# One ScalarE copy over two PSUM banks for all five transposed blocks of a probability tile

## The edit

The two banks turn_a and turn_b become halves of one PSUM tensor. ScalarE waits until all five blocks are transposed and copies them, 128x640, in one instruction. VectorE's copy, its semaphore and every wait on it are gone; TensorE waits for the one copy before it transposes the next tile.

```diff
@@ -183,8 +183,8 @@
 
 
         rows_ps = top.enter_context(nc.psum_tensor("rows_ps", [P, 2, 2, 512], F32))
-        turn_a = top.enter_context(nc.psum_tensor("turn_a", [P, 512], F32))
-        turn_b = top.enter_context(nc.psum_tensor("turn_b", [P, 512], F32))
+        turn_ps = top.enter_context(nc.psum_tensor("turn_ps", [P, 1024], F32))
+        turn_a, turn_b = turn_ps[:, 0:512], turn_ps[:, 512:1024]
         bank_c = top.enter_context(nc.psum_tensor("bank_c", [P, 512], F32))
         bank_d = top.enter_context(nc.psum_tensor("bank_d", [P, 512], F32))
         qk_bank, x_bank = bank_c, bank_d
@@ -203,7 +203,7 @@
         qk_turned, qk_copied = sem("qk_turned"), sem("qk_copied")
         scored, maxed, thresholded = sem("scored"), sem("maxed"), sem("thresholded")
         exped, masked, eps_added, inverted = sem("exped"), sem("masked"), sem("eps_added"), sem("inverted")
-        normed, turned, a_copied, b_copied = sem("normed"), sem("turned"), sem("a_copied"), sem("b_copied")
+        normed, turned, a_copied = sem("normed"), sem("turned"), sem("a_copied")
         x_summed, x_copied = sem("x_summed"), sem("x_copied")
         x_stored = [sem("x_stored0"), sem("x_stored1")]
         stage_loaded = [sem(f"stage_loaded{i}") for i in range(RING)]
@@ -723,15 +723,8 @@
                 need(dve, eps_added, TILES, d, m // 2 + 1)
                 dve.reciprocal(row_inv[:, c:c + 2], row_sum_eps[:, c:c + 2]).then_inc(inverted, 1)
 
-            def copy_b(d, m):
-                need(dve, x_summed, 2 * GROUPS, d, summed_before(m))
-                need(dve, turned, 2 * BODY, d, 2 * m + 2)
-                dve.tensor_copy(p_at(m, BLOCKS_A, NB), turned_as(m, turn_b, NB - BLOCKS_A)).then_inc(b_copied, 1)
-
             def slot(d, m):
                 if m % 2 == 0:
-                    if tile_lives(d, m - TURN_LAG):
-                        copy_b(d, m - TURN_LAG)
                     if tile_lives(d, m - 2):
                         sum_eps(d, m - 2)
                     if tile_lives(d, m):
@@ -753,7 +744,7 @@
                     slot(d, m)
 
             bodies(dve, BODIES1, body)
-            for m in range(TURN_LAG):
+            for m in range(2):
                 slot(BODIES1, m)
 
 
@@ -868,8 +859,8 @@
 
             def copy_a(d, m):
                 need(act, x_summed, 2 * GROUPS, d, summed_before(m))
-                need(act, turned, 2 * BODY, d, 2 * m + 1)
-                act.activation(p_at(m, 0, BLOCKS_A), turned_as(m, turn_a, BLOCKS_A), ACT.Copy).then_inc(a_copied, 1)
+                need(act, turned, 2 * BODY, d, 2 * m + 2)
+                act.activation(p_at(m, 0, NB), turned_as(m, turn_ps, NB), ACT.Copy).then_inc(a_copied, 1)
 
             def copy_qk(d, e, i):
                 u, bank = unit_of(d, e, i)
@@ -1125,7 +1116,6 @@
                 for b in range(BLOCKS_A):
                     ins = pe.transpose(turn_a[:, P * b:P * b + P], probs[:, m % PR, P * b:P * b + P], ident[:, :])
                 ins.then_inc(turned, 1)
-                need(pe, b_copied, BODY, d, m)
                 for b in range(BLOCKS_A, NB):
                     at = P * (b - BLOCKS_A)
                     ins = pe.transpose(turn_b[:, at:at + P], probs[:, m % PR, P * b:P * b + P], ident[:, :])
@@ -1137,7 +1127,6 @@
                 e = pair % 2
                 if b0 == 0:
                     need(pe, a_copied, BODY, d, m + 1)
-                    need(pe, b_copied, BODY, d, m + 1)
                     need(pe, v_loaded[e], 32, d, 32 * (pair // 2 + 1))
                     need(pe, x_copied, 2 * GROUPS, d, GROUPS * pair + g + 1)
                 n = WIDE if g else 2 * P
@@ -1222,7 +1211,6 @@
                     pe.wait_ge(wo_lo, f + 1)
                     if f == 0:
                         pe.wait_ge(a_copied, TILES * PAIRS)
-                        pe.wait_ge(b_copied, TILES * PAIRS)
                         pe.wait_ge(x_copied, GROUPS * PAIRS + 1)
                         pe.wait_ge(qk_copied, UNITS * PAIRS)
                 for t in range(KT):
```

## What the kernel has to compute

```python
scores = scale * np.matmul(q, k.transpose(0, 1, 3, 2))
thresh = np.max(scores, axis=-1, keepdims=True) - tau
scores = np.where(scores >= thresh, scores, -1000000000.0)
scores = scores - np.max(scores, axis=-1, keepdims=True)
attn = np.exp(scores)
attn = attn / (np.sum(attn, axis=-1, keepdims=True) + 1e-09)
return np.matmul(attn, v).astype(np.float32)
...
x = _moe_ref(x=x, **moe_kwargs)
return _moe2_ref(x=x, **moe2_kwargs)
```

## The kernel as it stood

| what | value |
|---|---|
| median of 3 runs | 940.85 us (939.75 to 941.4) |
| the profiled execution's own time, and its span | 941.59 us, 939.8 us |
| busy over the span | TensorE 97%, VectorE 51%, GpSimd 51%, ScalarE 44% |
| TensorE's granted clock over the span | 0.999 of full speed |
| L872, ScalarE copy of turn_a, 128x512, 30 to 335 us | x141, 598 ns mean, 84.3 us busy |
| L729, VectorE copy of turn_b, 128x128, 30 to 335 us | x141, 285 ns mean, 40.1 us busy |
| L898, ScalarE exponential, 128x576, 30 to 335 us | x138, 742 ns mean |
| L1126, TensorE transposes into turn_a, share of the chain that ended last | 7% |

### Profiler output for the unedited kernel

One profiled execution on the slowest core, in us unless ns is written; L12 is line 12 of the kernel. 1 busy time (PEld: TensorE's weight loads), 2 busy tenths in 40 slices (PEclk: granted clock), 3 DMA queues, 4 the chain that ended last, 5 costly groups with the idle time before them and its releaser, 6 DMA issues.

```text
span 939.8 us, 18038 instructions
## 1 busy us (share of the span) xinstructions
PE 915.5 (97%) x5600; PEld 817.2 (87%) x5600; DVE 479.7 (51%) x1108; ACT 417.2 (44%) x758; POOL 479.6 (51%) x729
## 2 busy tenths in 40 slices
PE   4999999999999899999999999999999999999998
PEld 4877877877777699999999999999999888888886
DVE  5888888888888443322322322322324544444443
ACT  3777777787777543322322222222223422222221
POOL 6887887888875486333233233232752333333320
PEclk9999999999999999999999999999999999999999
DMA  4434544454343010010100100100231211111101
GB/s 121 136 104 136 141 113 124 121 137 132 101 119 110 19 42 17 1 51 17 35 18 17 34 17 18 33 17 22 89 101 45 68 45 45 45 45 45 45 23 34
DMA packets 67542, 60.68 MB, mean 65 GB/s; under 512 B 14128, under 2 KB 59184, under 8 KB 67504
## 3 DMA queue, kind: packets, MB, share of 16 engines
q1 hardware_dynamic: 53936, 46.03, 17.7%
q10 hardware_dynamic: 13568, 14.16, 4.6%
HBM read 36.18 MB, written 14.16 MB: 54 GB/s over the span
## 4 chain that ended last, share of the span: by engine, by line
PE 95%; ACT 2%; DVE 1%; issue 1%; SPq 0%; DMA 0%; POOL 0%; ACTq 0%; POOLq 0%; DVEq 0%
PE rows_ps L1211 21%; PE rows_ps L1267 10%; PE bank_d L1146 9%; PE rows_ps L1163 9%; PE turn_a L1126 7%; PE turn_a L1231 5%; PE turn_b L1231 5%; PE bank_c L1231 5%; PE bank_d L1231 5%; PE bank_d L1289 5%; PE bank_c L1289 5%; PE bank_c L1116 2%; PE turn_b L1131 2%; PE turn_a L1277 1%; PE turn_b L1277 1%
## 5 line engine op out<-in xcount | busy, mean ns | idle before, releaser
L463 POOL TENSOR_TENSOR act_l<-gate,act_h 128x384 fp32r<-128x384 f32 x96 | 97.2, 1012 | 224.1 <-ACT act_h L991 224.1
L1211 PE MATMUL rows_ps<-x_parts,wi_h 128*128 128x384 f32 x768 | 210.7, 334 | 0.0
L771 DVE TENSOR_TENSOR gate<-rows_ps,half_relu 128x384 f32<-128x384 f32 x96 | 53.6, 558 | 274.3 <-ACT half_relu L987 274.3
L1211 PEld LDWEIGHTS rows_ps<-x_parts,wi_h 128*128 128x128 f32 x768 | 140.1, 188 | 0.9 <-issue 0.9
L1211 PE MATMUL rows_ps<-x_parts,wi_l 128*128 128x384 f32 x384 | 128.3, 334 | 0.0
L711 DVE SCALAR_TENSOR_TENSOR probs<-rows_ps,thresh,probs 128x576 f32<-128x576 f32 x144 | 117.5, 816 | 18.7 <-ACT probs L898 18.1
L898 ACT ACTIVATE probs<-rows_ps,row_max 128x576 f32<-128x576 f32 x144 | 106.9, 742 | 34.8 <-DVE row_max L705 33.1
L987 ACT ACTIVATE half_relu<-rows_ps,halves 128x384 f32<-128x384 f32 x96 | 55.8, 581 | 147.5 <-PE rows_ps L1211 147.4
L1163 PE MATMUL rows_ps<-k_t,q_t 128*128 128x288 f32 x640 | 115.5, 315 | 3.8 <-DVE q_t L693 2.3
L705 DVE TENSOR_REDUCE row_max<-rows_ps 128x1 f32<-128x576 f32 x144 | 107.9, 752 | 21.8 <-PE rows_ps L1163 17.7
L503 POOL TENSOR_SCALAR probs<-probs,row_inv 128x576 f32<-128x576 f32 x144 | 107.4, 746 | 2.8 <-issue 1.5
(11 more groups left out here) (139 smaller groups left out, 1861.2 us busy)
## 6 DMA issues: line engine op xcount, KB each, us to landing
q_t<-q_t SPq DMA_DIRECT2D x30, 320.0 KB, 4.4
stage<-in_moe_w_in SPq DMA_DIRECT2D x24, 256.0 KB, 3.0
q_raw<-in_q SPq DMA_DIRECT2D x16, 256.0 KB, 2.6
k_raw<-in_k SPq DMA_DIRECT2D x16, 256.0 KB, 2.6
v_raw<-in_v SPq DMA_DIRECT2D x16, 256.0 KB, 2.7
wo_raw<-in_moe_w_out SPq DMA_DIRECT2D x8, 512.0 KB, 3.9
y_raw<-x_scratch SPq DMA_DIRECT2D x16, 256.0 KB, 2.8
out<-y_out ACTq DMA_DIRECT2D x16, 256.0 KB, 2.3
```

Source lines behind the costliest of these rows:

```text
L463: pool.tensor_tensor(dst, src, rounded.bitcast(F32), ALU.subtract).then_inc(done, 1)
L1211: ins = pe.matmul(rows_ps[:, 0, m % 2, 0:CH], w[:, t, P * f:P * f + P], x[:, e, t, :], start=(i == 0), stop=(i == len(jobs) - 1))
```

## Expected

The prediction took TensorE to bound the kernel where the change acts. It added 2.0 us for 10 longer waits and 0.2 us for the drain to 940.85 us, giving 943.0 us, range 941.0 to 945.5 us.

## Measured

Change in run time: +0.27%.

The kernel with the change took 943.27 us (median of 7 runs, 941.81 to 945.18) against 940.85 us before: a ratio of 1.0027, 95% interval 1.0017 to 1.0036. In a second set of runs it took 943.74 us (9 runs) against 941.23 us, ratio 1.0028 (1.0018 to 1.0038). It is slower by a little over a quarter of a per cent.

The account below looks back on a forecast made before the run.

Parts of the forecast that it names:

- What bounds the stage: Attention stage: TensorE bounds it, busy 39.33 of 40 us; removing VectorE's copy, some 41 us over 144 tiles, counts nothing.
- The size of one wait: Two tiles transposed with nothing between: ScalarE's copy starts 0.07 to 0.1 us later, runs 0.11 us longer, together 0.2 us.
- Every added wait is lost in full: Attention stage: TensorE's 10 waits for ScalarE's copy each add 0.2 us to the kernel's time, 2.0 us.
- The drain: Where the attention stage drains: 0.2 us added, since exponentials queue behind ScalarE's longer copies.
- The start of the stage: Start of attention: no term of its own; its waits fall under the 10 waits at 0.2 us each.
- The sum: Whole kernel: 940.85 us before plus 2.2 us, about 943.0 us.
- The rival: Attention's short score waits, start and drain: freed VectorE masks earlier, saving more than copies add, about 940.0 us; no separate chance.

## Looking back

### Why the prediction was right, and which of its steps were not

The prediction said 943.0 us (941.0 to 945.5) and "slower" as the likeliest; 943.27 was measured. The main cause is the one it named: the change puts VectorE's copy, which TensorE hardly waited for, on ScalarE, which TensorE does wait for. Where one body of the attention loop ends and the next begins (below: an edge), two tiles are transposed with nothing between. There TensorE's wait for ScalarE's copy was 0.67 us before and 0.89 after, and its waits for that copy over the attention stage grew from 6.6 to 8.9 us.

- **What bounds the stage: right.** TensorE was busy 39.33 of 40 us before and 39.12 after. Taking 3 us of each 40 from VectorE bought almost nothing: with a 280 ns dummy operation put back on VectorE, a loop body was 37.72 us long against 37.68, and the kernel took 944.11 us against 943.74.
- **The size of one wait: right, and for both reasons given.** It was put at 0.07 to 0.1 us for the later start plus 0.11 for the columns. With the start of the copy delayed alone, and its columns as before, the wait was 0.78 us and the kernel took 942.37 us against 941.14, so each part of the wait is 0.11. The copy took 703 ns for 640 columns and 598 for 512.
- **Every added wait is lost in full (10 waits at 0.2 us, 2.0 us): wrong in the loop.** A loop body grew by 0.13 us (37.55 to 37.68), not by the 0.22 of its wait. Right after the edge, scores follow a mask, and the mask follows ScalarE's exponential; this second chain sets what lasts at the edge. The scores started 3.05 us after the first transposes of the edge before, 3.14 with the change, and 3.14 with the later start alone: there the start counts and the longer copy does not. The other 0.04 us of the body's growth came later in it and was not traced. With the fifth block copied by ScalarE in an instruction of its own, the wait was back at 0.67 us, the body was yet longer, 37.75 us, and the kernel took 942.86 us against 941.14. So the wait for the bank is one of two ways in which ScalarE's work reaches TensorE, and taking it away doesn't take the cost away.
- **The drain (0.2 us beside its two waits, so 0.6 in all): right.** From the last edge to the end of the stage it was 48.46 us with TensorE's clock whole, against 47.84: +0.62. The two waits grew by 0.21 us each (0.73 to 0.94), and the other 0.20 lay ahead of them. With the last 13 tiles copied as before it was 47.80.
- **The start of the stage (one of the ten waits, so 0.2 us, and another 0.2 for the first edge): about right, and not settled.** A wait ahead of those ten, left out of the sum, was 0.29 us before and 0.51 with the change. In the profile with the whole clock the changed kernel was 0.65 us late at the first edge; 0.17 of that was there at the first transposes (22.83 and 23.00 us), before the change can act. That leaves about 0.5 us: the 0.22 of the edge itself and 0.26 ahead of it. The 0.26 isn't shown to come from the change: with the dummy operation on VectorE, whose copies were as wide and whose early wait was 0.51 too, the first edge came 29.48 us after the first transposes (52.30 - 22.82), 0.22 more than the 29.26 before.
- **The sum: near by luck.** 0.5 up to the first edge, 0.8 in six bodies and 0.6 in the drain make 1.9 us of the 2.1 us between the two profiled spans, where the forecast had 0.4, 1.2 and 0.6. The loop was counted 0.4 us too dear. The medians of the device time differ by 2.4 to 2.5 us, some 0.5 more than the trace accounts for, and this unexplained part about makes up for it. Some 0.2 us of it lies outside the span of the core's instructions: device time less span was 2.0 us in the median with the change and 1.8 before, and the median spans differ by 2.3 us (941.7 and 939.4). The rest is not settled. Runs of one kernel spread over 2 us (939.71 to 941.90 before), and the first edge came at 51.45 to 52.74 us in the profiles of the kernels, so the start of the program is one place where such a difference can hide.
- **The rival (a freed VectorE masks earlier, some 940.0 us): wrong.** The short waits of scores for the mask were 0.5 us in all before and 0.4 after. What the mask itself waits for is mostly ScalarE's exponential, and that wait grew from 18.1 to 29.2 us.

### What to carry to other kernels

Here an engine at 86% (34.31 of 40 us) that TensorE hardly waits for was a better home for a copy than one at 75% (30.06) that TensorE does wait for; read who is waited for, not who is fuller. A merged instruction also waits for the last of its inputs and gives back its buffers only at its end: here the 0.11 us of later start cost as much at the loop's edge as the whole change (0.09 us each). And a wait that ends beside another chain isn't lost in full when it grows, nor won in full when it goes: compare the length of a loop body, not the wait.

### What the runs showed of the hardware

- In the profiled execution of the change TensorE's clock fell from 2.4 to 1.2 GHz in the middle of the program and cost 1.60 us, after a stretch busy for 0.71 of 1.50 us. The Trainium skill, "TensorE: Matmul & The Clock Gate", section "Part 1: The HAM clock gate", says that the clock follows how busy TensorE has been. This trace fits that but doesn't show it: the other two profiles with the same wide waits (0.94 us twice) kept the whole clock, and in one of them TensorE was also busy for 0.71 of 1.50 us at the same place. So these waits alone don't decide it. Three runs of 21 with the wide waits passed 945 us, and none of 33 of the three kernels with ScalarE's later start, two copies or old drain, where they were 0.73 or 0.84; whether the wider waits bring it wasn't settled.
- A copy of 128 columns from SBUF to SBUF on VectorE took 209 ns at best beside a busy GpSimd; of two such copies in a row the first took 612 ns in the median and the second 238, while a maximum over the same tile took 273 to 289. The Trainium skill, "SBUF — State Buffer", section "Summary: rules for kernel authors", says that of VectorE in a 2-port mode and GpSimd the one that issues second is blocked until the first finishes. The spread of the copies would fit that, but no run here shows that they ran in such a mode or waited for GpSimd.
- ScalarE's DMA issue of 0.34 us held back its next exponential at the loop's edge. Before the change the issue ended at 202.08 us (201.74 + 0.34) and the exponential started at 202.20, with the change at 202.78 and 202.89, and with the later start alone at 201.92 and 202.02: 0.10 to 0.12 us after it each time. Where no DMA is issued, the next instruction starts about 0.1 us before the end of the one ahead of it (307.70 against 307.21 + 0.60 below, in the kernel before); at the edge before the change it started 0.06 us behind that end.

```profile
307.21 0.60 ACT L872 ACTIVATE p_t<-turn_a 128x512 f32<-128x512 f32 x1 [0.42 <-PE turn_a L1126]
307.70 0.52 ACT L1006 ACTIVATE x_parts<-x_raw 128x384 fp32r<-128x384 f32 x1
```
